# Fourier tables split by two engines, convolution taps in other slots, first operands by DMA

### What is the reference?

```python
q_bits = (einsum('bhsd,dk->bhsk', q, proj) > 0)      # 2 x 8 heads, 768 x 64, 6 bits
mask = q_bucket[:, :, :, None] == k_bucket[:, :, None, :]
scores = where(mask, q @ k.T / sqrt(64), -1e9)
x = softmax(scores) @ v                              # to (2, 768, 512)

gate_pre = sum_k conv_w[k] * xp[:, k:k + S, :]       # 5 taps, causal, per channel
x = (sigmoid(gate_pre) * (x @ w_val)) @ w_out        # 512 x 512

X = real(fft(fft(x, axis=1), axis=2))                # 768, then 512
u = x + X
un = (u - mean(u)) / sqrt(var(u) + 1e-6)
out = u + relu(un @ w_ch1) @ w_ch2                   # 512 -> 2048 -> 512
```

### Which lines change?

Four things are changed.

- Fourier tables: loaded in 4 chunks of 840 columns straight into a buffer `wb_raw` that `wb_lo` later overwrites in place. The loads are issued at unit 93, once all scores are done. ACT makes `wb_hi` between the gate splits, POOL makes `wb_lo`.
- Taps: of each pair of heads, taps 0 and 1 are at units 19 and 20 and not 21 and 23 (plus 12 for each later pair); the last slot's taps, `x_lo` of the second batch and two folds change places on DVE, and one sigmoid on ACT.
- First operands: two copies of the first head go by DMA and not by POOL.
- Second pair: POOL scales it at the very beginning of its loop, over all 128 rows, and its rounding, subtraction, hash and stacking are one unit earlier.

```diff
-HASH_1 = 4
+HASH_1 = 3
-WB_CH = 2 * (-(-WB_USED // (2 * NH)))
-WB_COLS = WB_CH * NH
+WB_N = 4
+WB_CH = 2 * (-(-WB_USED // (2 * WB_N)))
+WB_COLS = WB_CH * WB_N
+TAP_AT = (19, 20, 25, 27, 29)
...
         wb_hi = at(0, "wb_hi", WB_COLS, F32R)
-        wb_lo = after("wb_lo", WB_COLS, F32R)
+        wb_raw = after("wb_raw", WB_COLS)
+        wb_lo = at(top[0] - 4 * WB_COLS, "wb_lo", WB_COLS, F32R)
...
@@ SyncE
             sp.dma_start(ident[:, :], ident_in).then_inc(ident_loaded, 16)
+            sp.wait_ge(qk_hi_ready, 1)
+            sp.dma_start(bits(a2q[0][0:D, :]), bits(qk_hi[0][0:D, :])).then_inc(set_loaded[0], 16)
+            sp.dma_start(bits(a1k[0][D:P, :]), bits(qk_hi[0][D:P, :])).then_inc(set_loaded[0], 16)
             sp.wait_ge(first_lo, 1)
...
+                if i == UNITS - 3:
+                    sp.wait_ge(s_done, UNITS)
+                    for p in range(WB_N):
+                        sp.dma_start(wb_raw[:, p * WB_CH:(p + 1) * WB_CH], w_b[p, :, :]).then_inc(wb_loaded[p], 16)
...
-                if i % (2 * T) == 11 and 0 < pair + 2 < NPAIR and i > 0 or i == 2:
-                    stack(2 if i == 2 else 2 * (pair + 2))
+                if i % (2 * T) == 11 and 0 < pair + 2 < NPAIR and i > 0 or i == 1:
+                    stack(2 if i == 1 else 2 * (pair + 2))
...
-            load_chunks(w_b, NH, stg_b, WB_CH, wb_loaded, wb_split)
...
@@ GpSimd
+            def scale_qk(n):
+                pool.wait_ge(qk_loaded[n], 16)
+                pool.wait_ge(pen_loaded, 16)
+                pool.tensor_tensor(qk_raw[n][:, :], qk_raw[n][:, :], pencol[:, 1:2].to_broadcast([P, S]), ALU.mult).then_inc(qk_scaled, 1)
...
                 if i == FIRST:
-                    pool.wait_ge(qk_hi_ready, 1)
-                    for dst, rows in ((a1k, slice(D, P)), (a2q, slice(0, D))):
-                        pool.tensor_tensor(dst[0][rows, :], bits(qk_hi[0][rows, :]), ones[rows, 0:1].to_broadcast([D, S]),
-                                           ALU.mult).then_inc(first_rows, 1)
-                    pool.wait_ge(first_rows, 4)
-                if i % (2 * T) == 9 and 1 < pair + 2 < NPAIR or i == 2:
-                    lo_qk(2 if i == 2 else 2 * (pair + 2))
+                    scale_qk(2)
+                    scale_qk(3)
+                if i % (2 * T) == 9 and 1 < pair + 2 < NPAIR or i == 1:
+                    lo_qk(2 if i == 1 else 2 * (pair + 2))
...
-            def split_chunks(pairs, stg, ch, hi, lo, loaded, hi_done, split):
-                with pool.Fori(*pairs) as i:
-                    for par in range(2):
-                        raw = stg[:, par * ch:(par + 1) * ch]
-                        at_ = bass.ds((2 * i + par) * ch, ch)
-                        pool.wait_ge(loaded[par], 16 * (i + 1))
-                        copy(hi[:, at_], raw).then_inc(hi_done, 1)
-                        pool.wait_ge(hi_done, 2 * i + par + 1)
-                        pool.tensor_tensor(lo[:, at_], raw, bits(hi[:, at_]), ALU.subtract).then_inc(split, 1)
+            def lo_table(p):
+                at_ = slice(p * WB_CH, (p + 1) * WB_CH)
+                pool.wait_ge(wb_hi_done, p + 1)
+                pool.tensor_tensor(wb_lo[:, at_], wb_raw[:, at_], bits(wb_hi[:, at_]), ALU.subtract).then_inc(wb_split, 1)
...
@@ ScalarE
-                act.wait_ge(qk_loaded[n % RAWS], 16 * (n // RAWS + 1))
-                act.activation(qk_raw[n % RAWS][0:D, :], qk_raw[n % RAWS][0:D, :], ACT.Copy, scale=SCALE).then_inc(qk_scaled, 1)
+                if n >= RAWS:
+                    act.wait_ge(qk_loaded[n % RAWS], 16 * (n // RAWS + 1))
+                    act.activation(qk_raw[n % RAWS][0:D, :], qk_raw[n % RAWS][0:D, :], ACT.Copy, scale=SCALE).then_inc(qk_scaled, 1)
...
-                if i % (2 * T) == 8 and 1 < pair + 2 < NPAIR or i == 1:
-                    hi_qk(2 if i == 1 else 2 * (pair + 2))
+                if i % (2 * T) == 8 and 1 < pair + 2 < NPAIR or i == 0:
+                    hi_qk(2 if i == 0 else 2 * (pair + 2))
...
+            def hi_table(p):
+                at_ = slice(p * WB_CH, (p + 1) * WB_CH)
+                act.wait_ge(wb_loaded[p], 16)
+                act.copy(wb_hi[:, at_], wb_raw[:, at_]).then_inc(wb_hi_done, 1)
...
             for i in range(CT - 1, 2 * CT):
                 hi_gv(0, i)
+                if i < CT - 1 + WB_N:
+                    hi_table(i - CT + 1)
...
-            sigmoids(1)
+            sigmoids(1, range(CT - 1))
             for k in range(HT, T):
                 copy_y(0, k)
+            sigmoids(1, range(CT - 1, CT))
...
@@ VectorE
-                slot, tap = (i - 21) // (2 * T), (i - 21) % (2 * T) // 2
-                if 0 <= slot < NPAIR - 2 and (i - 21) % 2 == 0 and tap < KCONV:
-                    convolve(slot, tap)
+                for tap, first in enumerate(TAP_AT):
+                    if i >= first and (i - first) % (2 * T) == 0 and (i - first) // (2 * T) < NPAIR - 2:
+                        convolve((i - first) // (2 * T), tap)
...
+            for c in range(CT):
+                lo_x(1, c)
+            for tap in range(KCONV):
+                convolve(NPAIR - 1, tap)
             fold_tile(0, 0)
             fold_tile(0, 1)
-            for tap in range(KCONV):
-                convolve(NPAIR - 1, tap)
-            for c in range(CT):
-                lo_x(1, c)
```

More of the change, by code:

```diff
@@ L180, in build @@
         gv = after("gv", 2 * HALF)
-        assert top[0] <= (arena_size - 8 * WB_CH) // 32 * 32
-        stg_b_at = (arena_size - 8 * WB_CH) // 32 * 32
-        stg_b = at(stg_b_at, "stg_b", 2 * WB_CH)
         a1q = [at(0, "a1q0", S, F32R)]
@@ L226, in build @@
         rec_b = after("rec_b", S)
-        assert top[0] <= stg_b_at
         w1_hi = at(wa_at, "w1_hi", W1_COLS, F32R)
@@ L333, in build @@
         g_lo_ready = sem("g_lo_ready")
-        wb_loaded = [sem(f"wb_loaded{i}") for i in range(2)]
+        wb_loaded = [sem(f"wb_loaded{i}") for i in range(WB_N)]
         wb_hi_done = sem("wb_hi_done")
@@ L383, in set_count @@
         def set_count(n):
-            return 128 * (n // SETS + 1) - (96 if n % SETS == 0 else 0)
+            return 128 * (n // SETS + 1) - (64 if n % SETS == 0 else 0)
         def low_qk_wait(engine, n):
@@ L495, in _ @@
                     load_v(n + 1)
-                if i % (2 * T) == 11 and 0 < pair + 2 < NPAIR and i > 0 or i == 2:
-                    stack(2 if i == 2 else 2 * (pair + 2))
+                if i % (2 * T) == 11 and 0 < pair + 2 < NPAIR and i > 0 or i == 1:
+                    stack(2 if i == 1 else 2 * (pair + 2))
                 if i % (2 * T) == 4 and 0 < pair + 1 < NPAIR:
                     stack_bits(2 * (pair + 1))
-                if i % (2 * T) == 5 and 1 < pair + 1 < NPAIR or i == 3:
+                if i % (2 * T) == 5 and 1 < pair + 1 < NPAIR or i == 2:
                     stack(2 * (pair + 1) + 1)
@@ L508, in _ @@
                     load_wa(n + 1)
-            def load_chunks(src, n_chunks, stg, ch, loaded, split):
-                for par in range(2):
[L513 to L518, removed]
-            load_chunks(w_b, NH, stg_b, WB_CH, wb_loaded, wb_split)
             def load_group(src, dst, part, loaded, g):
@@ L641, in _ @@
                 if i == FIRST:
-                    pool.wait_ge(qk_hi_ready, 1)
-                    for dst, rows in ((a1k, slice(D, P)), (a2q, slice(0, D))):
-                        pool.tensor_tensor(dst[0][rows, :], bits(qk_hi[0][rows, :]), ones[rows, 0:1].to_broadcast([D, S]),
-                                           ALU.mult).then_inc(first_rows, 1)
-                    pool.wait_ge(first_rows, 4)
-                if i % (2 * T) == 9 and 1 < pair + 2 < NPAIR or i == 2:
-                    lo_qk(2 if i == 2 else 2 * (pair + 2))
-                if i % (2 * T) == 11 and 1 < pair + 2 < NPAIR or i == 3:
-                    lo_qk(3 if i == 3 else 2 * (pair + 2) + 1)
+                    scale_qk(2)
+                    scale_qk(3)
+                if i % (2 * T) == 9 and 1 < pair + 2 < NPAIR or i == 1:
+                    lo_qk(2 if i == 1 else 2 * (pair + 2))
+                if i % (2 * T) == 11 and 1 < pair + 2 < NPAIR or i == 2:
+                    lo_qk(3 if i == 2 else 2 * (pair + 2) + 1)
                 if i in X_LOWS:
@@ L663, in lo_fold @@
                                    bits(f_hi[b][:, f * C:(f + 1) * C]), ALU.subtract).then_inc(f_lo_ready, 1)
-            def split_chunks(pairs, stg, ch, hi, lo, loaded, hi_done, split):
-                with pool.Fori(*pairs) as i:
-                    for par in range(2):
-                        raw = stg[:, par * ch:(par + 1) * ch]
-                        at_ = bass.ds((2 * i + par) * ch, ch)
-                        pool.wait_ge(loaded[par], 16 * (i + 1))
-                        copy(hi[:, at_], raw).then_inc(hi_done, 1)
-                        pool.wait_ge(hi_done, 2 * i + par + 1)
-                        pool.tensor_tensor(lo[:, at_], raw, bits(hi[:, at_]), ALU.subtract).then_inc(split, 1)
```

(29 more changed lines are left out.)

### Where does the old version spend its time?

One profiled execution on the slowest core, in us unless ns is written; L12 is line 12 of the kernel. 1 busy time (PEld: TensorE's weight loads), 2 busy tenths in 40 slices (PEclk: granted clock), 3 DMA queues, 4 the chain that ended last, 5 costly groups with the idle time before them and its releaser, 6 DMA issues.

```text
span 660.4 us, 10387 instructions
## 1 busy us (share of the span) xinstructions
PE 629.6 (95%) x3684; PEld 574.4 (87%) x3684; DVE 378.8 (57%) x607; ACT 320.4 (49%) x627; POOL 234.8 (36%) x259
## 2 busy tenths in 40 slices
PE   4899999999999999999799999999999999999997
PEld 4789888889898988988698899999989999999996
DVE  6677798989898988766646887212322232121112
ACT  4987969797878788553243643321211111111110
POOL 2525353556566578178517475230000000000000
PEclk9999999999999999999999999999999999999999
DMA  6846565665665430111031440001000100010001
GB/s 168 223 112 163 117 165 119 162 147 158 144 162 133 110 84 19 26 47 46 1 133 59 156 164 1 1 0 49 0 0 0 48 0 0 0 48 1 0 1 48
DMA packets 38409, 49.78 MB, mean 75 GB/s; under 512 B 18464, under 2 KB 22816, under 8 KB 38368
## 3 DMA queue, kind: packets, MB, share of 16 engines
q1 hardware_dynamic: 38288, 49.05, 27.8%
q10 hardware_dynamic: 80, 0.20, 0.1%
HBM read 25.00 MB, written 3.19 MB: 43 GB/s over the span
## 4 chain that ended last, share of the span: by engine, by line
PE 64%; DVE 11%; issue 8%; POOL 5%; DMA 4%; ACT 4%; SPq 3%; POOLq 0%; DVEq 0%; ACTq 0%
PE psum L1323 53%; PE psum L1399 4%; DVE gate L1071 3%; PE psum L1424 3%; DVE neg_max L1030 3%; DMA stg_b<-in_w_b 2%; ACT probs L769 2%; PE psum L1417 2%; PE psum L1418 2%; POOL xT L627 1%; DMA a2k<-hash_bits 1%; POOL qk_lo L606 1%; POOL wb_hi L559 1%; POOL wb_lo L674 1%; DVE sums L1046 1%
## 5 line engine op out<-in xcount | busy, mean ns | idle before, releaser
L1292 DVE SCALAR_TENSOR_TENSOR h_lo<-psum,h_hi 128x384 fp32r<-128x384 f32 x64 | 35.7, 558 | 170.5 <-ACT h_hi L975 170.5
L975 ACT ACTIVATE h_hi<-psum 128x384 fp32r<-128x384 f32 x64 | 31.5, 491 | 177.2 <-PE psum L1323 177.2
L1030 DVE TENSOR_REDUCE neg_max<-psum 128x1 f32<-128x770 f32 x96 | 91.2, 953 | 5.8 <-PE psum L1323 4.0
L769 ACT ACTIVATE probs<-psum,neg_max 128x768 f32<-128x768 f32 x96 | 86.6, 903 | 13.2 <-DVE neg_max L1030 12.0
L1323 PE MATMUL psum<-unt_hi,w_hi 128*128 (+1 forms) x256 | 87.0, 340 | 0.0
L1323 PE MATMUL psum<-unt_lo,w_hi 128*128 (+1 forms) x256 | 86.2, 337 | 0.0
L1323 PE MATMUL psum<-a1k,a1q 128*128 128x384 f32 x192 | 76.7, 399 | 9.8 <-ACT probs L769 8.0
L1323 PE MATMUL psum<-unt_hi,w_lo 128*128 (+1 forms) x256 | 85.9, 336 | 0.0
L1323 PE MATMUL psum<-w_lo,h_hi 128*128 128x512 f32 x192 | 75.9, 395 | 0.0
L1323 PE MATMUL psum<-w_hi,h_lo 128*128 128x512 f32 x192 | 75.8, 395 | 0.0
L1323 PE MATMUL psum<-w_hi,h_hi 128*128 128x512 f32 x192 | 74.6, 389 | 0.0
(11 more groups left out here) (151 smaller groups left out, 1386.8 us busy)
## 6 DMA issues: line engine op xcount, KB each, us to landing
w_raw<-in_w SPq DMA_DIRECT2D x8, 1024.0 KB, 7.6
qk_raw<-in_qk SPq DMA_DIRECT2D x16, 384.0 KB, 5.6
a1k<-qk_hi SPq DMA_DIRECT2D x30, 192.0 KB, 3.3
a2k<-qk_lo SPq DMA_DIRECT2D x16, 192.0 KB, 3.8
v<-in_v SPq DMA_DIRECT2D x16, 192.0 KB, 4.5
rec_b<-rec_dram SPq DMA_DIRECT2D x16, 192.0 KB, 3.9
out<-y SPq DMA_DIRECT2D x12, 256.0 KB, 2.1
a1q<-qk_hi SPq DMA_DIRECT2D x15, 192.0 KB, 2.8
```

The costliest lines, as they stand in the source:

```text
L769: act.activation(halves(probs[u % PBUF][:, :]), ring("s", u), ACT.Exp, bias=neg_max[:, col:col + 1], accum_out=den[:, col:col + 1]).then_i ...
L975: act.activation(h_hi[:, (j % 2) * HALF:(j % 2 + 1) * HALF], psum[:, j % 2, 0:HALF], ACT.Relu).then_inc(h_hi_ready, 1)
L1030: dve.tensor_reduce(neg_max[:, col:col + 1], psum[:, bank:bank + 2, 0:HALF + 1], AX.XY, ALU.max, negate=True).then_inc(max_done, 1)
L1292: dve.scalar_tensor_tensor(h_lo[:, half], psum[:, j % 2, 0:HALF], 0.0, bits(h_hi[:, half]), ALU.max, ALU.subtract).then_inc(h_lo_ready, 1)
```

### How long did it take before?

| | before |
|---|---|
| time, median of 3 | 663.03 us (662.68 to 663.35) |
| the profiled execution's own time | 662.33 us |
| its span in the profile | 660.4 us |
| PE busy | 629.6 us (95%) |
| DVE busy | 378.8 us (57%) |
| ACT busy | 320.4 us (49%) |
| POOL busy | 234.8 us (36%) |
| granted PE clock | 0.999 |
| DMA moved | 49.78 MB |

### What was expected?

TensorE was taken to bound the kernel, busy 629.6 of 660.4 us, so only its idle time could be won back. Start 1.5, attention 2 and middle 4.7 sum to 8.2 us, hence 654.8 us, range 651.0 to 658.8.

### What happened to the run time?

Change in run time: -0.93%.

| | before | after |
|---|---|---|
| time, median (lowest to highest, 4 runs each) | 662.86 us (662.16 to 663.35) | 656.4 us (654.97 to 657.26) |
| ratio after/before, 95% interval | | 0.9907 (0.9889 to 0.9924) |
| the profiled execution's own time | 662.33 us | 657.0 us |
| its span | 660.4 us | 655.2 us |

The kernel became 6.5 us faster by the medians, where 8.2 us was forecast.

The account below looks back on a forecast made before the run.

Parts of the forecast that it names:

- the start: Start of the kernel: copies by DMA and an earlier hash, against a later second pair, net about 1.5 us gained.
- attention: Attention: the second tap no longer runs beside GpSimd's qk_lo, and some waits for probs shrink; 2 us gained.
- the 2 us of the forecast: Start: with the copies moved to DMA, the first hash starts about 1.3 us earlier; 2 us taken for the second.
- The term that failed: Start: ScalarE and the first V split may wait 1 to 2 us because GpSimd must scale the second pair first.
- a wait of 1.2 us for the hash bits: Start: the earlier hash should remove TensorE's 1.18 us wait for the bits.
- The middle: Middle: loads into place, ScalarE rounding and GpSimd subtractions end before the folds are ready; about 4.7 us return.
- The old stall: Middle: TensorE idles 4.4 us in 315 to 330 us and waits another 0.9 us before that for VectorE's x_lo.
- The step that failed: Middle: four GpSimd table subtractions, about 2.1 us each alone, double when shared, end before the folds are ready.
- this collision: Middle: table splits beside VectorE's x_lo and taps could give the middle stall back, part of the 665 us losing case.
- The strongest way to lose: ScalarE stuck behind GpSimd's scaling at the start, and table splits beside x_lo and taps: 665 us; chance of slower 0.03.

### Why was the prediction right, and which terms were wrong?

**The outcome.** The kernel became faster because TensorE, busy 95% of the span, lost less time waiting. Three of four parts of the change gain: the taps in other slots alone brought 5.4 us (657.56 us against 662.99), the tables alone 3.4 us (659.6), the first head's copies by DMA alone 3.2 us (659.77). The fourth loses: with the second pair's preparation put back to ScalarE and to its old units the kernel took 652.1 us instead of 656.4. The gains add up to 12.0 us; the kernel that has just these three gained 10.9 us, so they overlap a little. The fourth part takes 4.3 us back, and 6.5 us are left. The main cause of the gain is the largest part: the convolution taps no longer run on VectorE beside GpSimd's subtractions and ahead of the sums, which is worth 5.4 us.

**The direction and the total held** (8.2 us forecast, 6.5 us measured). That the total came so near is luck: its terms erred in both directions. In the traces the start was forecast to gain 1.5 us and lost 3.0 us, attention was forecast at 2 us and gained 5.2 us, and what lies behind it was forecast at 4.7 us and gained 3.0 us.

**The start was forecast as a net gain of 1.5 us, and was a loss.** Half of it was right: GpSimd's copies had stretched VectorE's first subtraction from 1.01 to 2.31 us and its 64-row copy from 0.56 to 1.71 us, and with DMA in their place the first exponential began at 13.09 us and not at 15.10, the 2 us of the forecast. The kernel before with only this change was 3.2 us faster, but only 1.6 us of that was there by the tenth of VectorE's 48 sums; the rest came within attention, and with the taps moved too the lead stays at 1.4 to 1.7 us. The term that failed was the price of preparing the second pair one unit earlier with GpSimd scaling it, put at 1 to 2 us. It took ScalarE's stand for the whole price. ScalarE had reached its rounding at about 17.7 us and stood 2.14 us, until the pair was loaded (18.38 us) and scaled, and the next exponential was behind it. TensorE then waited 3.54 us for that exponential, 1.53 us for GpSimd's subtraction ahead of the early hash, and 1.47 us for the exponential after it, 6.5 us in all; between 22 and 24 us its granted clock was 0.50. The part removed a wait of 1.2 us for the hash bits, as forecast. At the tenth sums the changed kernel was 3.0 us behind, and putting this part back alone returned 4.3 us. With GpSimd still scaling, but everything at the old units, the kernel took 653.67 us: the earlier unit and the scaling both cost, 1.8 to 2.7 us and 1.6 to 2.6 us, and the runs do not settle which costs more.

**Attention was forecast at 2 us and brought 5.4 us.** The mechanism was right: the second tap ran beside GpSimd's subtraction, took 2.46 instead of 1.01 us, and stood before the sums, the maxima and so the exponentials that TensorE needs. The size was read from the wrong row. The waits of the matmuls for sums add up to 1.6 us. But from the tenth to the last sums, 5.4 us shorter with the taps moved, the idle time of the matmuls fell by 2.3 us only; their busy time fell by 3.15 us for the same 1297 matmuls at the same granted clock. So more than half of what was won back had counted as busy in the matmuls' row. The waits of the weight loads show it: 16.3 us in that stretch before, 9.8 us with the taps moved.

On the collision of the two engines, the Trainium skill, SBUF — State Buffer, section Who interferes with whom, states that a VectorE instruction with two SBUF inputs contends with a GpSimd instruction that reads SBUF, and that one with a single SBUF input outside the two-port modes does not. The traces agree with that rule: the tap and g_lo read two tiles of SBUF and were stretched (1.01 to 2.46 us, 0.55 to 1.95 us), while gv, one input of which is PSUM, took 0.55 us beside the same GpSimd work.

**The middle was forecast at 4.7 us and brought 3.4 us (3.0 us in the traces).** The old stall went as said: TensorE's 4.4 us of idle time between 315 and 330 us, and its 0.9 us for x_lo, are gone. The step that failed was that GpSimd's four table subtractions, with ScalarE making the rounded part, were taken as harmless. The forecast let GpSimd pay for the sharing, at double its 2.1 us each; they took 2.2 us each, and VectorE paid. They run as one block of 8.80 us beside VectorE's g_lo (the second part of the gated operand of the output products), the last two of which took 1.95 us each instead of 0.55. TensorE waited 1.95 us for them, and from 287.9 to 291.2 us it ran at a granted clock of 0.50, the 1.2 GHz level, and issued a matmul of 512 columns each 0.427 us instead of 0.227 us: the nine matmuls from 287.89 us on took 3.64 us and not 2.05, so 1.6 us more. With the subtractions held back until the last g_lo, g_lo took 0.55 us, TensorE neither waited nor slowed down there, and the kernel took 653.98 us; the path behind the last sums shrank by 3.9 us. The forecast named this collision only for x_lo and the taps, which have slack: in that run four x_lo took 10.79 us, 2.7 us each where an undisturbed one takes 0.95 us, and delayed nothing.

**The strongest way to lose** named the right engine and place, ScalarE stuck behind GpSimd's scaling, but its 665 us would have needed the gains to fail as well.

### What carries over to other kernels?

Before an operation is moved earlier in an engine's queue, set the time at which its input is ready (here loaded at 18.4 us and scaled at 19.9 us) against the time at which the engine reaches it (17.7 us). What stands behind it in the queue, here an exponential, pays for the difference, and TensorE paid more than ScalarE did. Read TensorE's loss not only from the waits of its matmuls: compare the length of a stretch and the busy time of the same matmuls in it, and look at the waits of the weight loads for the cause. When one long block of GpSimd work replaces many short ones, look for the two-input VectorE operations that it will lie beside, and put it beside those that have slack.

### What did the runs show of the hardware?

- The granted clock fell to 0.50 behind a single stand of 1.95 us in a stretch in which TensorE had otherwise been busy, and stayed there for 3.3 us. In the kernel before, in the output products of the second batch, two stands of 1.96 and 1.61 us for g_lo lay 4.6 us apart, and the clock stayed at 1.00. What makes the difference is not shown. The Trainium skill, TensorE: Matmul & The Clock Gate, section HAM oscillation — how this bites in real kernels, describes waits for DMA, each followed by matmuls at the lower level; the trace agrees in the order of events, here behind a shorter wait, and for VectorE.
- Where GpSimd and VectorE each had four such subtractions in a row, both paid, VectorE more. An x_lo of 768 columns took 2.7 us beside a table subtraction and 0.95 us without one; a table subtraction of 836 columns took 2.71 us, where the first of the block took 1.99 us.
- In this kernel a lead at the start was not absorbed by the 200 us of attention behind it: a difference of 4.3 us at the tenth sums was 4.2 us at the last.
